# Expert stage of an mLSTM + MoE + FFN kernel: four token buffers, one transfer per stored expert, stores and loads in different pairs, expert numbers read together

## The chip, the cores and the metric

One core of a Trainium2 chip runs one program. The metric is the device time of one execution in microseconds (us), lower is better; the kernel before has a median of 905.33 us over 3 runs (903.1 to 905.97).

## What is computed

The reference chains three layers over 3072 tokens (4 batches of 768) of width 320:

```python
# 1. gated linear recurrence, 8 heads of width 40, 768 steps
m_new = max(f + m, i);  C = exp(f+m-m_new) * C + exp(i-m_new) * v k^T;  n = ... + exp(i-m_new) * k
y = sigmoid(o) * (C q) / max(|n.q|, 1)
# 2. mixture of 8 experts, one expert per token
e = argmax(x @ w_gate);  out = softmax(x @ w_gate)[e] * (relu(x @ w1[e]) @ w2[e])     # 320 -> 1024 -> 320
# 3. feed-forward layer
out = max(h, 0.01 h) @ w_out,  h = x @ w_in                                           # 320 -> 2048 -> 320
```

All inputs and outputs are float32.

## The kernel before, in words

The program is written engine by engine (SP, POOL, ACT, DVE, PE), each a list of instructions with semaphore waits. It has four stages.

**Recurrent stage** (about 36 to 238 us). 24 steps of 128 positions of one batch each; results go to the DRAM tensor `d_x`. Beside it, weights are loaded and split: a unit (one expert, or one half of the FFN, numbered 0 to 9 by the kernel) is loaded in float32 into one of the two halves of `stage`, squared on ACT (L636) for a scale, and written as a high and a low float16 part into `slotA`/`slotB` (ACT L651 the high part, DVE L925 the low part), five pieces (k = 0 to 4) each. Units are split in the order 2, 3, 0, 1, 4, 5, 6, 7, 8, 9. Units 0 and 1 stay in slots 0 and 1, where the experts are used; 2 to 7 are stored to DRAM (`d_wA`, `d_wB`) and read back into slots 0 and 1 when their turn comes; 8 and 9 are the FFN and stay in slots 2 and 3. ACT also writes zeros into `xreg`, the 128 x 7680 accumulator of the expert outputs, in five copies (L673) between steps 10 and 13.

**Routing stage** (about 238 to 270 us). DVE computes for each token its expert and its place, giving 31 **pairs**: a pair is 128 tokens of one expert. Tables go to SBUF: `tab_exp` (the expert of each pair), `idq` (token indices of each pair), and others.

**Expert stage** (about 270 to 541 us). For each pair p:

- POOL gathers the 128 token rows from `d_x` into `xt` by an indirect DMA (`fetch`, L580 to L586). There are two buffers, so fetch p waits for `xs_done`, the ACT copy of pair p-2.
- DVE scales the rows (`x_scale`, L1138 to L1154), ACT casts them (`x_cast`, L755 to L761, inc `xs_done`), PE transposes them (`x_turn`, L1414 to L1419), ACT and DVE make the high and low halves (`x_high` L739, `x_low` L1159, inc `m_xl`).
- PE computes the first product, 64 matmuls (`h_product`, L1429), ACT and DVE the halves of its relu (`h_high` L745, `h_low` L1164, inc `m_hl`), PE the second product, 24 matmuls (`y_product`, L1463), and DVE adds it to `xreg` with the token's gate (`y_gate` L1170, `y_add` L1181).

PE's order in pair p is h_product(p), y_product(p-1), x_turn(p+2). Slot 0 or 1 is chosen by a branch on the expert's number, which PE reads from the table with a register load just before each product (`expert`, L1473 and L1474):

```python
            def pair(p, i):
                h_product(p, i, expert(p))
                y_product(p - 1, 1 - i, expert(p - 1))
                x_turn(p + 2, i)
```

Pairs from 3 on run in `Fori` loops of two pairs per pass (L1501). They are interrupted where `PAIR_SCALE` asks for the sums of squares of a unit (`sums`, L1359, matmuls at L1370 and L1366, which wait for the unit's squares on ACT) and at pair 25 for a token table (L1523).

The weight work goes on beside the pairs, by tables keyed by p: `PAIR_SQ` (squares, ACT), `PAIR_SCALE` (scale, PE and DVE), `PAIR_HI` (high parts, ACT), `PAIR_LO` (low parts, DVE), `PAIR_STORE`. The last one, in `keep` (L763), makes ACT, at the end of its pair, wait for the low parts of unit x, issue two stores (L732, L733) and then the four loads of unit x+2 (L722 to L726). SP issues the loads of unit 5 (L325 to L334) once fetch 1 has landed (L458), then reads stored experts back (L466, L468) as slots 0 and 1 come free.

**FFN stage** (from about 541 us): dense, 6 groups of 512 tokens.

## Time and profile before

| | |
|---|---|
| median of 3 runs | 905.33 us |
| the profiled execution | 907.68 us, its span 906.0 us, mean granted TensorE clock 0.965 |
| PE busy | 768.4 us (85%) |
| DVE, ACT, POOL busy | 553.2 (61%), 388.5 (43%), 149.4 us (16%) |
| chain that ended last | PE 51%, DVE 17%, DMA 11%, issue 8%, ACT 6% |

"Issue" is time in which an engine waited for nothing that the profile shows. The row of the granted clock has ten-percent digits for 40 slices of 22.65 us each; it is 9 except in slices 11 and 12 (7 and 6) and one at the very end, and 9 stands for full or nearly full clock. A matmul row's duration overlaps the next one's start by about 0.16 us, so a gap printed as 0 between two groups of matmuls is one in which PE lost nothing.

### The profile page before, as it was taken

The numbers are of one execution on the slowest core, as the hardware profiler recorded it, in microseconds if no ns is written. First come the engines' busy times: TensorE is split into PE (matmuls) and PEld (weight loads), VectorE is DVE, ScalarE is ACT, GpSimd is POOL, SyncE is SP. The second block draws the span as 40 slices with busy tenths as digits, with TensorE's granted clock in tenths as the row PEclk, the third lists the DMA queues.
The fourth block names the chain that finished last, engine by engine and source line by source line (L and its number), as shares of the span: only waits on it lengthen the run. The fifth ranks groups of instructions, "written<-read, shape, count | busy, mean of one in ns | idle before, by whom it ended". The sixth has DMA issues, their size and how long they took to land.

```text
span 906.0 us, 17730 instructions
## 1 busy us (share of the span) xinstructions
PE 768.4 (85%) x6449; PEld 560.8 (62%) x6450; DVE 553.2 (61%) x1430; ACT 388.5 (43%) x711; POOL 149.4 (16%) x198
## 2 busy tenths in 40 slices
PE   0769888888538888999989989999999899999994
PEld 0668777777427676777778865555555455555552
DVE  7657997789676655664557665545455455454341
ACT  2336456556314555545555213343343433433432
POOL 4133343444221110101111000010010000100101
PEclk9989999999769999999999999999999999999998
DMA  4798599882023794295822000000000000000000
GB/s 113 197 240 228 177 326 307 225 259 86 23 68 113 265 371 138 93 331 212 280 82 81 1 3 1 1 30 1 1 30 1 9 22 0 30 0 0 30 1 29
DMA packets 49790, 99.79 MB, mean 110 GB/s; under 512 B 7694, under 2 KB 38094, under 8 KB 46638
## 3 DMA queue, kind: packets, MB, share of 16 engines
q1 hardware_dynamic: 40030, 67.72, 24.6%
q10 hardware_dynamic: 7040, 22.02, 7.3%
q0 software_dynamic: 2640, 9.01, 3.0%
q8 instruction: 46, 0.75, 0.3%
q14 instruction: 34, 0.28, 0.1%
HBM read 74.85 MB, written 23.89 MB: 109 GB/s over the span
## 4 chain that ended last, share of the span: by engine, by line
PE 51%; DVE 17%; DMA 11%; issue 8%; ACT 6%; SPq 3%; ACTq 1%; DVEq 1%; POOL 0%; POOLq 0%
PE bank L1429 21%; PE bank L1561 12%; PE bank L1463 8%; DMA stage<-wA 2%; DMA d_x<-slotA 2%; DMA d_x<-og 2%; DMA slotB<-v_in 2%; ACT stage L798 2%; PE bank L1309 2%; PE bank L1334 2%; DVE qk L1249 2%; DVE slotB L925 1%; DVE stage L1244 1%; DVE slotA L925 1%; DVE sxt L1224 1%
## 5 line engine op out<-in xcount | busy, mean ns | idle before, releaser
L1429 PE MATMUL bank<-stage,slotA 128*128 128x512 f16 x768 | 181.5, 379 | 0.0
L1561 PE MATMUL bank<-slotB,dec 128*128 128x320 f16 x768 | 160.5, 301 | 18.0 <-DVE qk L1249 13.2
L1244 DVE TENSOR_TENSOR stage<-bank,stage 128x512 f32<-128x512 f32 x96 | 66.4, 692 | 109.0 <-ACT stage L798 100.1
L1429 PE MATMUL bank<-qbd,slotA 128*128 128x128 f16 x1984 | 121.0, 224 | 7.7 <-issue 7.7
L1429 PEld LDWEIGHTS bank<-qbd,slotA 128*128 128x128 f16 x1984 | 117.5, 100 | 9.6 <-issue 9.2
L1429 PEld LDWEIGHTS bank<-stage,slotA 128*128 128x128 f16 x768 | 75.3, 98 | 74.4 <-issue 0.3
L1561 PEld LDWEIGHTS bank<-slotB,dec 128*128 128x128 f16 x768 | 73.3, 98 | 69.6 <-DVE qk L1249 23.8
L1561 PE MATMUL bank<-slotB,qk 128*128 128x320 f16 x384 | 115.5, 301 | 0.0
L1463 PE MATMUL bank<-slotB,emov 128*128 128x320 f16 x496 | 102.3, 299 | 13.4 <-issue 11.9
L798 ACT ACTIVATE stage<-bank 128x512 f32<-128x512 f32 x96 | 57.4, 598 | 130.6 <-PE bank L1429 128.8
L1249 DVE TENSOR_TENSOR qk<-stage,dec 128x512 f16<-128x512 f32 x96 | 66.3, 691 | 52.0 <-ACT dec L802 52.0
L802 ACT CAST dec<-stage 128x512 f16<-128x512 f32 x96 | 59.3, 618 | 75.5 <-DVE stage L1244 74.8
L603 POOL DMA_INDIRECT out<-stage,tok_i x24 | 23.7, 986 | 379.2 <-ACT stage L815 375.2
L1164 DVE SCALAR_TENSOR_TENSOR esta<-bank,emov 128x512 f16<-128x512 f32 x62 | 41.6, 688 | 55.9 <-ACT emov L745 55.9
L745 ACT ACTIVATE emov<-bank 128x512 f16<-128x512 f32 x62 | 35.9, 596 | 92.0 <-PE bank L1429 62.6
L1463 PE MATMUL bank<-slotB,esta 128*128 128x320 f16 x248 | 74.2, 299 | 0.9 <-issue 0.9
L584 POOL DMA_INDIRECT num<-d_x,idq x31 | 32.3, 1042 | 223.7 <-ACT qk L761 201.2
L683 ACT ACTIVATE dec<-bank 128x384 f32<-128x384 f32 (+1 forms) x72 | 32.7, 454 | 80.7 <-PE bank L1301 80.7
L1463 PEld LDWEIGHTS bank<-slotB,emov 128*128 128x128 f16 x496 | 46.0, 98 | 33.4 <-issue 16.9
L932 DVE TENSOR_TENSOR dec<-bank,dec 128x384 f32<-128x384 f32 (+1 forms) x72 | 36.4, 506 | 19.3 <-PE bank L1309 13.4
L1561 PEld LDWEIGHTS bank<-slotB,qk 128*128 128x128 f16 x384 | 37.8, 98 | 14.8
L925 DVE SCALAR_TENSOR_TENSOR slotA<-stage,wsc,slotA 128x1024 f16<-128x1024 f32 (+1 forms) x30 | 41.7, 1392 | 0.3
(255 smaller groups left out, 1227.7 us busy)
## 6 DMA issues: line engine op xcount, KB each, us to landing
stage<-wB SPq DMA_DIRECT2D x6, 1280.0 KB, 10.0
slotA<-d_wA SPq DMA_DIRECT2D x6, 1280.0 KB
slotB<-d_wB SPq DMA_DIRECT2D x6, 1280.0 KB, 8.3
stage<-wA SPq DMA_DIRECT2D x6, 1024.0 KB
d_wA<-slotA ACTq DMA_DIRECT2D x4, 1280.0 KB, 5.1
d_wB<-slotB ACTq DMA_DIRECT2D x4, 1280.0 KB, 10.9
stage<-wB ACTq DMA_DIRECT2D x4, 1280.0 KB, 21.9
qk<-qkT SPq DMA_DIRECT2D x12, 360.0 KB
```

The source lines that it names most:

```text
L683: a.activation(dec[i][:, 0:w], psE[i][:, 0:w], ACT.Exp).then_inc(d_done, 1)
L745: a.activation(hh[i][:, q * 512:(q + 1) * 512], bank[2 * i + q][:, :], ACT.Relu).then_inc(m_hh, 1)
L798: a.activation(ft[f % 2], bank[f % 2][:, :], ACT.Copy, scale=0.01).then_inc(f_t, 1)
L802: a.copy(fhi[f % 2], fgl[f % 2]).then_inc(f_hi, 1)
L925: v.scalar_tensor_tensor(o_, x, sc, h_, ALU.mult, ALU.subtract).then_inc(lo_done, 1)
L932: v.tensor_tensor(dec[i][:, 0:w], psS[i][:, 0:w], dec[i][:, 0:w], ALU.mult).then_inc(p_done, 1)
L1164: v.scalar_tensor_tensor(hl[i][:, q * 512:(q + 1) * 512], bank[2 * i + q][:, :], 0.0, hh[i][:, q * 512:(q + 1) * 512], ALU.max, ALU.subtra ...
L1244: v.tensor_tensor(fgl[f % 2], bank[f % 2][:, :], ft[f % 2], ALU.max).then_inc(f_g, 1)
L1249: v.tensor_tensor(flo[f % 2], fgl[f % 2], fhi[f % 2], ALU.subtract).then_inc(f_lo, 1)
L1429: ins = t_.matmul(pf, a[:, col:col + P], x(k), start=(q == 0), stop=(q == len(ops) - 1))
L1463: ins = t_.matmul(bank[4 + i][:, 0:DM], x[i][:, f * P:(f + 1) * P], slotB[s][:, c0:c0 + DM], start=(f == 0 and q == 0), stop=(f == NF - 1 ...
L1561: ins = t_.matmul(bank[4 + q][:, 0:DM], x[f % 2][:, q * P:(q + 1) * P], slotB[2 + f // NF][:, c0:c0 + DM], start=(f == 0 and z == 0), stop ...
```

## The change

1. `xt` gets four buffers (`NX = 4`; buffers 2 and 3 are the `og` tiles): four fetches go out at once, and fetch p waits for the ACT copy of pair p-4. SP's load of unit 5 now waits for fetch 3.
2. Slots A and B become one tile per slot and `d_wA`/`d_wB` one tensor `d_w`; a unit stored from ACT is one DMA instead of two.
3. Stores stay in `PAIR_STORE`, loads get a table of their own, `PAIR_LOAD`; they are never in the same pair. Squares, scales, high and low parts of units 6 to 9 move to later pairs, with two low parts in pairs 14, 24, 26, 27 and 28.
4. PE reads both expert numbers of a pair before h_product.
5. `xreg` is zeroed in one ACT copy in the routing stage instead of five in the recurrent stage.
6. Ten warming matmuls (128 x 384, L1488's kind) are put between x_turn(0) and x_turn(1).

```diff
-        xt_landed = [sem(f"xt_landed{i}") for i in range(2)]
+        xt_landed = [sem(f"xt_landed{i}") for i in range(NX)]
-        xt = [num[i][:, :, :].rearrange("p h d -> p (h d)")[:, 0:DM] for i in range(2)]
+        xt = [num[i][:, :, :].rearrange("p h d -> p (h d)")[:, 0:DM] for i in range(2)] + [og[i][:, :] for i in range(2)]
...
-            sp.wait_ge(xt_landed[1], 16)
+            sp.wait_ge(xt_landed[NX - 1], 16)
             sp.wait_ge(lo_done, lows_until(1))
             load_A(5)
...
-                if p >= 2:
-                    pool.wait_ge(xs_done, p - 1)
+                if p >= NX:
+                    pool.wait_ge(xs_done, p - NX + 1)
...
-                if (st, at) in ZEROS:
-                    n = ZEROS[st, at]
-                    a.copy(xreg[:, n * ZW:(n + 1) * ZW], zero[:, :].broadcast_to([P, ZW])).then_inc(y_zero, 1)
...
-            act.wait_ge(y_zero, len(ZEROS))
-            a.copy(ytouch[:, :], zero[:, :]).then_inc(m_y, 1)
+            a.copy(xreg[:, :], zero[:, :].broadcast_to([P, NST * DM])).then_inc(m_y, 1)
...
             def load_unit(x):
                 h = x % 2
+                act.wait_ge(lo_done, lows_until(x - 2))
...
             def store_unit(x):
                 act.wait_ge(lo_done, lows_until(x))
-                act.dma_start(d_wA[x - 2], slotA[SLOT[x]][:, :]).then_inc(stored[x], 16)
-                act.dma_start(d_wB[x - 2], slotB[SLOT[x]][:, :]).then_inc(stored[x], 16)
+                act.dma_start(d_w[x - 2], slot[SLOT[x]][:, :]).then_inc(stored[x], 16)
...
                 if p in PAIR_STORE:
-                    x = PAIR_STORE[p]
-                    store_unit(x)
-                    load_unit(x + 2)
+                    store_unit(PAIR_STORE[p])
+                if p in PAIR_LOAD:
+                    load_unit(PAIR_LOAD[p])
...
             x_turn(0, 0)
+            for _ in range(WARM // 2):
+                t_.matmul(bank[3][:, 0:GH * P], identb[:, :], maskb[:, :], start=True, stop=True)
             x_turn(1, 1)
...
             def pair(p, i):
-                h_product(p, i, expert(p))
-                y_product(p - 1, 1 - i, expert(p - 1))
+                now, before = expert(p), expert(p - 1)
+                h_product(p, i, now)
+                y_product(p - 1, 1 - i, before)
                 x_turn(p + 2, i)
...
-PAIR_SCALE = {3: 5, 7: 6, 11: 7, 21: 8}
+PAIR_SCALE = {3: 5, 9: 6, 13: 7, 23: 8}
...
-PAIR_STORE = {2: 4, 4: 5, 11: 6, 16: 7}
+PAIR_STORE = {2: 4, 4: 5, 13: 6, 17: 7}
+PAIR_LOAD = {3: 6, 6: 7, 14: 8, 18: 9}
```

The squares of units 6 to 9 (`PAIR_SQ`) were in pairs 5-6, 9-10, 14-15, 19-20 and are now in 6-7, 8 and 11, 16-17, 20-21.

How the PE order changes, from the end of h_product to y_product in a static pair (a pair outside the loops). Before, the expert's number is read between the two products:

```order
L1429 MATMUL bank<-qbd,slotA 128x128 x63
L1450 UNCONDITIONAL_BRANCH
L1474 TENSOR_LOAD tab_exp
L1474 ISA x2
L1468 REGISTER_ALU [waits m_hl]
L1468 COMPARE_AND_BRANCH
L1459 ISA
L1463 MATMUL bank<-slotB,emov 128x320 [waits wB_landed0]
```

After, both reads stand between x_turn of the pair ahead and h_product, and nothing but the branch is left between the products:

```order
L1414 MATMUL bank<-ident,qk 128x128 [waits m_xl,xs_done]
L1414 MATMUL bank<-ident,qk 128x128 x2
L1469 TENSOR_LOAD tab_exp
L1469 ISA x2
L1469 TENSOR_LOAD tab_exp
L1469 ISA x2
L1443 REGISTER_ALU [waits m_hl,m_xl]
L1443 COMPARE_AND_BRANCH
L1433 ISA
L1424 MATMUL bank<-qbd,slot 128x128 [waits wA_landed0]
```

```order
L1445 UNCONDITIONAL_BRANCH
L1463 REGISTER_ALU [waits m_hl]
L1463 COMPARE_AND_BRANCH
L1454 ISA
L1458 MATMUL bank<-slot,emov 128x320 [waits wB_landed0]
```

One register load and its two register instructions moved from the second place to the first, in every pair from 1 to 28.

ACT's order around the store of unit 6, before (end of pair 11; `qk`, `qbd` and `emov` are the tiles of x_cast, x_high and h_high):

```order
L739 CAST qbd<-bank 128x384 [waits m_h,mtr]
L732 DMA d_wA<-slotA 128x5120 [waits lo_done]
L733 DMA d_wB<-slotB 128x5120
L722 DMA stage<-wA 128x2x1024
L725 DMA stage<-wA 64x1024 x2
L726 DMA stage<-wB 128x8x320
L745 ACTIVATE emov<-bank 128x512 [waits m_h] x2
```

After (end of pairs 13 and 14):

```order
L734 CAST qbd<-bank 128x384 [waits m_h,mtr]
L728 DMA d_w<-slot 128x10240 [waits lo_done]
L740 ACTIVATE emov<-bank 128x512 [waits m_h] x2
L650 ACTIVATE slot<-stage,wsc 128x1024
L650 ACTIVATE slot<-stage,wsc 128x4x320
L755 ACTIVATE qk<-num,sxs 128x320 [waits mtr,xs_scale]
L756 ACTIVATE qk<-num,sxs 128x64
L734 CAST qbd<-bank 128x384 [waits m_h,mtr]
L718 DMA stage<-wA 128x2x1024 [waits lo_done]
L721 DMA stage<-wA 64x1024 x2
L722 DMA stage<-wB 128x8x320
```

The four loads moved one pair behind the store, with a full pair of ACT work between them.

## Rows read from the trace of the kernel before

**Rows 1.** Expert stage: start:end, length, busy PE, PEld, DVE, ACT, POOL, clock, DMA, GB/s.

```profile
281.64:525.31 243.67, 220.01 (x2692) 187.53 (x2692) 145.68 (x346) 123.08 (x218) 26.64 (x26) 0.98 0.51 174
```

**Rows 2.** PE in order of time, an undisturbed pair: start, length, instruction, idle before.

```profile
356.28 3.74 PE L1429 MATMUL bank<-qbd,slotA 128*128 128x128 f16 x64
360.38 0.44 PE L1463 MATMUL bank<-slotB,emov 128*128 128x320 f16 x2 [0.37 <-issue]
...
363.65 0.49 PE L1419 MATMUL bank<-ident,qk 128*128 128x128 f32 x3
363.98 3.74 PE L1429 MATMUL bank<-qbd,slotA 128*128 128x128 f16 x64
```

**Rows 3.** What PE waited for from 281 to 526 us: total, times, longest.

```profile
PE bank L1463 <- issue: 12.2, 25, 1.7
PE bank L1429 <- issue: 7.3, 7, 1.3
PE bank L1370 <- ACT xw L636: 2.8, 2, 2.3
PE bank L1366 <- ACT xw L636: 0.6, 1, 0.6
```

**Rows 4.** PE's sequencer (PEldq): the register loads of the whole run (ns min/median/max), then 358.5 to 361 us.

```profile
L1474 PEldq TENSOR_LOAD <-tab_exp x62: 296/303/1148, 269.3 to 536.0; - x62
...
L1448 PEldq COMPARE_BRANCH  x1: 174/174/174, 358.9 to 358.9; - x1
...
L1474 PEldq TENSOR_LOAD <-tab_exp x1: 313/313/313, 359.2 to 359.2; - x1
...
L1468 PEldq ALU_OP  x1: 44/44/44, 360.1 to 360.1; - x1
```

**Rows 5.** PE's sequencer, last instruction before the h_product of 363.98 and of 413.76 us.

```profile
L1438 PEldq FUSED_REGOPS  x1: 37/37/37, 362.7 to 362.7; - x1
...
L1438 PEldq FUSED_REGOPS  x1: 37/37/37, 413.3 to 413.3; - x1
```

**Rows 6.** PE in order of time around the sums of unit 6, ahead of pair 7.

```profile
334.95 0.39 PE L1370 MATMUL bank<-sq,onesf 128*128 128x5 f32 x2 [2.32 <-ACT xw L636]
336.32 5.37 PE L1429 MATMUL bank<-qbd,slotA 128*128 128x128 f16 x64 [0.98 <-issue]
```

**Rows 7.** PE in order of time, the next pair (8), first pass of a loop body.

```profile
347.26 3.23 PE L1429 MATMUL bank<-qbd,slotA 128*128 128x128 f16 x55 [1.11 <-issue]
...
353.24 0.30 PE L1463 MATMUL bank<-slotB,emov 128*128 128x320 f16 x1 [1.73 <-issue]
```

**Rows 8.** Start of the expert stage in order of time: POOL, DVE and PE.

```profile
267.70 1.21 POOL L584 DMA_INDIRECT num<-d_x,idq  x1 [2.91 <-ACT qk L761]
...
275.24 0.49 DVE L1150 TENSOR_REDUCE sxt<-num 128x1 f32<-128x320 f32 x1 [4.03 <-DMA num<-d_x,idq]
...
270.55 4.76 PE L1429 MATMUL bank<-qbd,slotA 128*128 128x128 f16 x64 [0.45 <-issue]
279.06 0.77 PE L1496 MATMUL bank<-qbd,state 128*128 128x31 bf16 x23 [3.74 <-DVE vv L1111]
```

**Rows 9.** ACT after the issues of pair 2, then its longest wait for a load (unit 8's squares, pair 14).

```profile
306.68 1.09 ACT L745 ACTIVATE emov<-bank 128x512 f16<-128x512 f32 x2 [8.78 <-issue]
...
408.19 1.06 ACT L636 ACTIVATE xw<-stage 128x1024 bf16<-128x1024 f32 x1 [5.47 <-DMA stage<-wA]
```

**Rows 10.** DMA issues by engine, with KB and us to landing: whole run (ACT), 265 to 345 us (SP).

```profile
stage<-wB ACTq DMA_DIRECT2D x4, 1280.0 KB, 21.9
...
stage<-wB SPq DMA_DIRECT2D x1, 1280.0 KB, 11.0
```

**Rows 11.** ACT: the five zero copies, and its idle time ahead of the first x_cast.

```profile
L673 ACT COPY xreg<-zero x5: 1462/1462/1462, 121.6 to 146.4; 128x1536 f32<-128x1536 f32 x5
...
266.15 0.56 ACT L760 ACTIVATE qk<-num,sxs 128x320 f32<-128x320 f32 x1 [16.63 <-DVE sxs L1154]
```

**Rows 12.** DVE: the low parts, from the page's costliest groups.

```profile
L925 DVE SCALAR_TENSOR_TENSOR slotA<-stage,wsc,slotA 128x1024 f16<-128x1024 f32 (+1 forms) x30 | 41.7, 1392 | 0.3
```

More of the change, by code:

```diff
@@ L80, in build @@
         d_wl = dram("d_wl", (BH, NC), F32)
-        d_wA = dram("d_wA", (NE, P, 5 * FE), F16)
-        d_wB = dram("d_wB", (NE, P, NF * 2 * DM), F16)
+        d_w = dram("d_w", (NE, P, 5 * FE + NF * 2 * DM), F16)
         d_x = dram("d_x", (NTOK, DM), F32)
-        slotA = [sb(f"slotA{i}", [P, 5 * FE], F16) for i in range(4)]
-        slotB = [sb(f"slotB{i}", [P, NF * 2 * DM], F16) for i in range(4)]
+        slot = [sb(f"slot{i}", [P, 5 * FE + NF * 2 * DM], F16) for i in range(4)]
+        slotA = [t[:, 0:5 * FE] for t in slot]
+        slotB = [t[:, 5 * FE:] for t in slot]
         SA, SB_ = 3 * FE, NF * DM
@@ L199, in build @@
         xs_chain, xs_done, mtr, m_xh, m_xl = sem("xs_chain"), sem("xs_done"), sem("mtr"), sem("m_xh"), sem("m_xl")
-        yg_done, xs_scale, y_zero = sem("yg_done"), sem("xs_scale"), sem("y_zero")
+        yg_done, xs_scale = sem("yg_done"), sem("xs_scale")
         m_h, m_hh, m_hl, m_o, m_y = sem("m_h"), sem("m_hh"), sem("m_hl"), sem("m_o"), sem("m_y")
@@ L339, in store_A @@
                 sp.wait_ge(lo_done, lows_until(x, 3))
-                sp.dma_start(d_wA[x - 2], slotA[SLOT[x]][:, :]).then_inc(stored[x], 16)
+                sp.dma_start(d_w[x - 2, :, 0:5 * FE], slotA[SLOT[x]][:, :]).then_inc(stored[x], 16)
             def store_B(x):
                 sp.wait_ge(lo_done, lows_until(x))
-                sp.dma_start(d_wB[x - 2], slotB[SLOT[x]][:, :]).then_inc(stored[x], 16)
+                sp.dma_start(d_w[x - 2, :, 5 * FE:], slotB[SLOT[x]][:, :]).then_inc(stored[x], 16)
             def load(c, b):
@@ L463, in _ @@
                 last = sp.value_load(tab_last[0:1, e - 2:e - 1], min_val=0, max_val=NPAIR)
-                sp.wait_ge(stored[e], 32)
+                sp.wait_ge(stored[e], stores(e))
                 sp.wait_ge(m_h, 2 * (last + 1))
-                sp.dma_start(slotA[e % 2][:, :], d_wA[e - 2]).then_inc(wA_landed[e % 2], 16)
+                sp.dma_start(slotA[e % 2][:, :], d_w[e - 2, :, 0:5 * FE]).then_inc(wA_landed[e % 2], 16)
                 sp.wait_ge(m_o, last + 1)
-                sp.dma_start(slotB[e % 2][:, :], d_wB[e - 2]).then_inc(wB_landed[e % 2], 16)
+                sp.dma_start(slotB[e % 2][:, :], d_w[e - 2, :, 5 * FE:]).then_inc(wB_landed[e % 2], 16)
         @block.gpsimd
@@ L580, in fetch @@
             def fetch(p):
-                if p >= 2:
-                    pool.wait_ge(xs_done, p - 1)
-                g.indirect_dma_start(out=xt[p % 2], out_offset=None, in_=d_x,
+                if p >= NX:
+                    pool.wait_ge(xs_done, p - NX + 1)
+                g.indirect_dma_start(out=xt[p % NX], out_offset=None, in_=d_x,
                                      in_offset=bass.IndirectOffsetOnAxis(ap=idq[:, p:p + 1], axis=0)
-                                     ).then_inc(xt_landed[p % 2], 16)
-            for p in range(2):
+                                     ).then_inc(xt_landed[p % NX], 16)
+            for p in range(NX):
                 fetch(p)
@@ L594, in _ @@
                     pool.wait_ge(w[i], 16)
-            for p in range(2, NPAIR):
+            for p in range(NX, NPAIR):
                 fetch(p)
@@ L750, in jobs @@
                     if k == 0 and x >= NS + 1:
-                        act.wait_ge(stored[x - 2], 32)
+                        act.wait_ge(stored[x - 2], stores(x - 2))
                     high(x, k)
@@ L759, in x_cast @@
                     act.wait_ge(mtr, p - 1)
-                a.activation(xsc[i][:, 0:DM], xt[i][:, 0:DM], ACT.Copy, scale=sxs[:, i:i + 1])
-                a.activation(xsc[i][:, DM:3 * P], xt[i][:, 2 * P:DM], ACT.Copy, scale=sxs[:, i:i + 1]).then_inc(xs_done, 1)
+                a.activation(xsc[i][:, 0:DM], xt[p % NX][:, 0:DM], ACT.Copy, scale=sxs[:, i:i + 1])
+                a.activation(xsc[i][:, DM:3 * P], xt[p % NX][:, 2 * P:DM], ACT.Copy, scale=sxs[:, i:i + 1]).then_inc(xs_done, 1)
             def keep(p):
                 if p in PAIR_STORE:
-                    x = PAIR_STORE[p]
-                    store_unit(x)
-                    load_unit(x + 2)
+                    store_unit(PAIR_STORE[p])
+                if p in PAIR_LOAD:
+                    load_unit(PAIR_LOAD[p])
             x_cast(0, 0)
@@ L1138, in x_scale @@
             def x_scale(p, i):
-                dve.wait_ge(xt_landed[i], 16 * (p // 2 + 1))
+                dve.wait_ge(xt_landed[p % NX], 16 * (p // NX + 1))
                 if p >= 2:
@@ L1593, in _ @@
             f_second(NGR - 1, 2 * NF - 1)
-ZW = NST * DM // 5
+NX = 4
 WARM = 20
@@ L1672, in scale_of, with stores @@
     return min(x, 8)
+def stores(x):
+    return 32 if x < 4 else 16
 def loads_until(x):
```

16 lines of the change are left out of this document (7 added, 9 removed), and 8 rows, old and new, of the table PAIR_LO.

## The prediction

> **What bounds the kernel now.** I read the chain by line first (the page's fourth part): PE leads, and L1429 and L1463 stand high in it, the products of the expert stage and, for L1429, of the FFN too. The change touches the expert stage, so next came the busy time in that stretch [rows 1]: from the start of h_product(1) to that of h_product(30) 243.67 us, PE busy 220.0, DVE 145.7, ACT 123.1, granted clock 0.98. That is 29 periods of 8.40 us. Then PE in order of time [rows 2]: an undisturbed pair runs from 356.28 to 363.98, 7.70 us. In it h_product takes 3.74 us, of which the last 0.16 overlap the next group, y_product comes 4.10 after h_product's start instead of 3.58, and y_product to x_turn to h_product lose nothing. So one undisturbed pair is 7.18 us of matmuls and 0.52 us of a hole between the products, which the profile calls issue (0.37 plus the hidden 0.16). PE's waits [rows 3] say that this is the pattern: 25 times, 12.2 us in all. The sequencer [rows 4] shows what fills it: the closing branch of h_product at 358.9, the register load of the expert's number at 359.2, its register work until about 359.9, and the second branch at 360.1 to 360.3. The sequencer was only about 1 us ahead of the array, and this takes 1.5. Neither ACT nor DVE is in that hole. The rest of the distance from 7.70 to 8.40 is in a few places: the sums of squares [rows 3, 6], two stalls in the middle of products [rows 7], and slow passes while transfers are dense. Ahead of the stretch stands one wait for a gather [rows 8].
>
> 29 periods of 7.18 are 208.2, so PE loses 35.5 us in the stretch. The estimates below are parts of these 35.5, but for the start.
>
> **The change, part by part.**
>
> *Both reads ahead of h_product: gain.* The hole closes if the sequencer can reach y_product's first matmul before h_product ends. Of the 1.5 us from 358.9 to 360.38, the load and its followers take about 0.75 (359.2 to 359.9 and the small gap behind). Without them the matmul is issued at about 359.6, and h_product ends at 359.86: nothing is lost. I added the hole (gap plus 0.16) over the 29 places from PE in order of time: 14.7 us, which is the 12.2 of [rows 3], less 2.7 that lie within a y_product, plus 0.5 put down to a late y_add and 29 x 0.16. Four of the 29 have other parts (0.9 to 1.5 us each while transfers run, when a load takes up to 1148 ns [rows 4]). I take 13.0; ends 0 and 14.7.
>
> *The same: cost.* A second load, 0.75 us, now stands ahead of h_product, in each of 28 pairs. What hides it is the sequencer's lead over the array, built up in y_product. It is 1.24 us before the h_product of 363.98 and 0.46 before that of 413.76 [rows 5], about 0.1 of it needed. The first hides the second load wholly, the second leaves 0.4 open. I take a loss of 0.1 a pair over 24 pairs within loops, 2.4 us; 2.0 more for the few pairs in which a load is slow; and 0.7 each at pairs 3 and 25, where a matmul group just before leaves no lead: together 5.8, ends 0 and 21 (28 x 0.75).
>
> The Trainium skill (DMA: Bandwidth & Descriptors, Latency and other measured facts) gives a register load a floor of about 600 ns; that speaks against this edit, since two of them would then be 0.3 us each dearer than in this trace, an estimate from that page of 7 us over 24 pairs. The trace's median of 303 ns disagrees, and the sum goes by it.
>
> *Sums of squares later than their squares: gain.* Ahead of pairs 7, 11 and 21 PE waits for ACT's last square (2.8 + 0.6 us [rows 3]), and as its sequencer has then no lead, the loop entry behind costs another 0.98 [rows 6] and the like. From the end of x_turn to h_product it is 3.7 us at pair 7 (332.63, which is 334.95 less 2.32, to 336.32), and by the same reading 2.1 and 2.2 at the other two (a wait of about 0.55, 0.4 of sums, 1.15 of loop entry), 7.9 in all. Now the squares end two pairs before their sums, the sequencer runs through, and 0.2 us of matmuls each stay. With the second read in the way I take 6.5; ends 3.4 (the waits alone) and 7.3. After two of the three the h_product runs slow, 5.37 us instead of 3.74 [rows 6], with a granted clock between 1.2 and 2.4 GHz in that stretch; PE had idled for over 2 us before. With no idle time there I take 2.5 of the 3.3 us back; ends 0 and 3.3.
>
> *Stalls inside products.* The two of pair 8 [rows 7] come in the first pass of a loop body, 5 to 10 us after a read-back was issued. The first passes now lie at pairs 3, 9, 13 and 23; at 9 no load of ACT's is in flight any more, at 13 a store starts. I take 1.5 of the 2.84 us; ends -1.5 and 2.8.
>
> The Trainium skill (Runtime: NRT & Kernel Launch, Instruction fetch mechanics) says that a taken branch whose target is outside the fetched window stalls for a fetch. By it these stalls would come with every new loop body wherever it lies, and this term would be 0. In the trace the steady passes show none, with the branch at 174 ns [rows 4]; whether first passes always stall, one trace doesn't tell.
>
> *Four buffers.* Fetch 2 waits for the first x_cast, is issued at 267.70 and holds DVE until 275.24, and so the gate rows, for which PE waits 3.74 us [rows 8]. With four buffers fetches 2 and 3 go out before 267. DVE is free from 271.2 on (275.24 less 4.03); x_scale and the three gate rows take 3.8 us, so PE waits until about 275.2 or, with the ten warming matmuls in front of x_turn(1), 275.6, instead of 279.06. Gain 3.4 with a little for the slow h_product(0), 4.76 us [rows 8]; ends 1.5 and 5. Later fetches were never waited for, so the buffers bring nothing more. SP's load of unit 5 goes out 3 us later behind fetch 3; alone in its queue it lands in 11.0 us [rows 10], by about 284, and its first squares come at about 282.6 with the other tensor, which is ahead in the queue: covered.
>
> *Stores and loads apart.* ACT's end of pair 2 keeps h_high(3) waiting for 8.78 us [rows 9], yet PE's y_product(3) is a period away, and it showed in no wait of PE. ACT is the busy part here with 123 of 244 us, so it catches up. I cost it at 0. One store fewer is one issue of 0.4 us fewer, four times, beside PE: 0. Loads now come without a store ahead in their queue; with one they took 21.9 us, without it SP's took 11.0 [rows 10].
>
> *Zeroes.* Five copies of 1462 ns [rows 11] leave ACT in steps 10 to 13, where ACT idles anyway; one of about 7 us enters ahead of the first x_cast, where ACT idles for 16.6 us [rows 11]. Cover stays 9 us. 0 on both sides, ends -0.5 and 1.
>
> *Crowding at the end.* Pair 23 now has the scale of unit 8, a low part and the token table on DVE; pairs 24 and 26 to 28 have two low parts of 1.39 us [rows 12]. DVE's 145.7 us busy [rows 1] less 29 low parts of 1.39 is 3.6 us a pair, about 4.4 with the register loads between its instructions, so with two parts 7.2, just a period. A lag of up to 5 us is harmless, since y_product(p) comes a period after h_low(p) can start. Cost 1; ends 0 and 4.
>
> Sum: 13.0 - 5.8 + 6.5 + 2.5 + 1.5 + 3.4 - 1.0 = 20.1. From the profiled 907.68 that gives 887.6. The median of the runs shown is 2.35 lower, so I forecast **885.3 us**.
>
> **Rivals.**
>
> *The read only moves.* If the lead ahead of h_product is mostly as short as before 413.76, each pair loses about 0.45 there: 10.8 instead of 2.4. For it: the faster pairs give the lead less time. Against it: 1.24 at 363.98. Then 20.1 - 8.4 = 11.7 gained, **893.6**.
>
> *ACT waits for a late load, mildly.* Units 7, 8 and 9 are now loaded at the end of pairs 6, 14 and 18, and squared from pairs 8, 16 and 20 on, some 8 us later; before it was over 20. A wait of 5.47 us for a load cost PE nothing [rows 9]. With loads landing some 3 us beyond what ACT's slack bears, 3 x 2.3 = 7 us are lost: **892**.
>
> *The same, whole: slower.* If a load needs 22 us as before [rows 10], because it was the dense read-backs and not the store ahead that made it slow, ACT stands 14 us in each of three pairs. 5 of them are slack and 9 hold up h_high and with it PE: 27 us lost against 20 gained, **912**. It decides from a landing time of about 13 us on; at 20 us the gain is gone.
>
> *It doesn't do what it says.* The hole is kept by something else that ends there, say the wait on the slot's load, and x_turn's side pays: 13 - 0 turns to nothing, and what is left of the sum is 7 less the unforeseen, in the worst case no change, **904**.
>
> **How the numbers follow.** Chances: the forecast 0.60, own range 878 to 891; the read only moves 0.22; late loads mildly 0.08; wholly 0.05; nothing done 0.05. The range of 8 in 10 runs from 876 to 898: it takes in the first three cases and the bounds of the terms as far as they are likely together. A change of 0.3% (2.7 us) is about what these runs can tell from none. Faster by more: the first three cases and a little of the last, 0.91; within it 0.04; slower 0.05.
>
> **What would show it.** Right: y_product starts 3.6 us after h_product with no gap, undisturbed periods of 7.2 to 7.4 us, x_turn to h_product in under 0.6 us, no wait on L1370's counterpart, the gate matmuls by 276 us, h_product(30) at about 505 instead of 525.3. Wrong: gaps of 0.3 us and more ahead of h_product in most pairs (first rival); ACT waiting for `stage` in pairs 8, 16 or 20, with PE waits for the high parts behind it (second and third); DVE behind by more than 5 us at pair 28, or a longer stretch from y_product(28) to the FFN, which I expect unchanged at 15 us.

## The result, and the profile after

The changed kernel took **890.23 us** (median of four runs, 889.34 to 890.42), against 904.22 for the kernel before beside it: ratio 0.985, interval 0.9817 to 0.9876. Six more runs of it in a later set (called a_again below) gave 888.62 against 903.37, ratio 0.983, 0.9804 to 0.9856. It is faster by 14 to 15 us; I had forecast 885.3, 20 less than the 905.33 that the kernel before had in its first three runs. The profiled execution of after has 890.42 us and a span of 888.7, where before had 907.68 and 906.0.

The expert stage first, from the start of h_product(1) to that of h_product(30): the windows of the kernel after, with the columns of [rows 1].

```profile
279.12:508.31 229.19, 215.11 (x2692) 185.38 (x2693) 145.55 (x344) 123.65 (x216) 26.02 (x23) 0.99 0.53 184
```

Before, h_product(30) starts at 525.47; the window of [rows 1] ends two matmuls earlier, so its length is 243.83 us rather than 243.67. Against that the stretch is 14.6 us shorter: PE stands idle 14.1 us in place of 23.7, and is busy 5.1 us less. Most of the 5.1 is no saving of work: the last 0.16 us of a matmul group, counted as busy ahead of a hole, hides behind the next group where there is none, and some 22 holes are gone (about 3.5 us, an estimate). The rest is the clock, 0.99 in place of 0.98 on the mean. What follows the stretch is the same, 380.4 us against 380.5 (in every kernel run here it was 380.3 to 380.7). So the rest of the 17.3 us between the two profiles is the start, 2.5 us earlier.

PE in order of time in the kernel after, a pair in which sums stand ahead of h_product (unit 6's, now ahead of pair 9):

```profile
348.36 0.49 PE L1414 MATMUL bank<-ident,qk 128*128 128x128 f32 x3
348.68 0.28 PE L1365 MATMUL bank<-sq,onesf 128*128 128x5 f32 x2
348.83 3.75 PE L1424 MATMUL bank<-qbd,slot 128*128 128x128 f16 x64
352.41 0.43 PE L1458 MATMUL bank<-slot,emov 128*128 128x320 f16 x2
```

L1424 is h_product, L1458 y_product, L1414 x_turn, L1365 the sums. No row has a gap in brackets, y_product comes 3.58 us after h_product's start (4.10 in [rows 2]), and the sums cost nothing where they cost 3.7 us ahead of pair 7 [rows 6]. Twelve of the 29 periods are now 7.16 to 7.17 us and six more 7.20 to 7.34, as against 7.70. These signs are there, then. Two others are not: h_product(30) starts at 508.3 and not at 505, and x_turn to h_product is not always under 0.6 us. PE's waits from 281 to 526 us (total, times, longest) say where a part of the hole went.

```profile
PE bank L1424 <- issue: 12.1, 9, 3.0
PE bank L1458 <- issue: 2.2, 4, 0.9
PE bank L1535 <- DVE yinv L1224: 1.5, 2, 0.9
PE bank L1458 <- DVE esta L1159: 0.7, 1, 0.7
PE bank L1458 <- DVE xreg L1176: 0.4, 1, 0.4
```

Ahead of y_product the issue waits fell from 12.2 to 2.2 us [rows 3]; ahead of and inside h_product they rose from 7.3 to 12.1. Not 0.1 us a pair, as I had them, but a few long ones: 297.03 (1.76 us), 307.34 and 313.11 (below), 327.09 (1.13), 394.81, 425.32 (1.55) and 472.09 (1.55). Around the two longest, the gaps of PE, and then PE's sequencer (ns min/median/max): its register loads from 300 to 310 us, what it did behind them, and its register loads of the whole run:

```profile
307.34 3.58 PE L1424 MATMUL bank<-qbd,slot 128*128 128x128 f16 x61 [2.98 <-issue]
313.11 0.48 PE L1424 MATMUL bank<-qbd,slot 128*128 128x128 f16 x3 [2.19 <-issue]
```

```profile
L1469 PEldq TENSOR_LOAD <-tab_exp x2: 1021/1332/1643, 302.0 to 303.4; - x2
...
L1430 PEldq EVENT_SEMAPHORE  x1: 51/51/51, 305.3 to 305.3; - x1
L1443 PEldq ALU_OP  x1: 44/44/44, 306.7 to 306.7; - x1
...
L1469 PEldq TENSOR_LOAD <-tab_exp x62: 296/304/1643, 267.1 to 518.8; - x62
```

The two register loads ahead of pair 4 took 1021 and 1643 ns, 2.7 us in place of 0.6 by the median. That is not the whole hole: the loads and their followers were through at 305.4, the last semaphore that h_product(4) needs had been given at 299.0, and still the sequencer's next instruction came at 306.7, 1.35 us later. Three more of the long gaps stand behind slow loads: 327.09 (1328 and 947 ns), 394.81 (927 ns) and 425.32 (902 and 1089 ns). Ahead of 297.03 and 472.09 both loads took 305 to 314 ns; there a small group of matmuls stands just before (sums, token table), the sequencer has no lead, and the gap is 1.76 and 1.55 us where the kernel before, with one read, had 0.84 and 0.78. The windows show what else ran:

```profile
297.00:307.00 10.00, 7.33 (x91) 6.22 (x91) 7.41 (x22) 5.36 (x8) 1.81 (x2) 1.00 0.93 350
307.00:319.00 12.00, 9.38 (x98) 7.25 (x99) 5.88 (x12) 4.54 (x7) 1.31 (x1) 0.86 0.99 306
319.00:327.00 8.00, 6.97 (x88) 5.86 (x85) 5.13 (x13) 2.79 (x6) 1.77 (x2) 1.00 0.96 329
327.00:349.00 22.00, 21.91 (x278) 19.12 (x279) 10.91 (x30) 14.57 (x27) 1.89 (x2) 1.00 0.95 330
```

The transfers moved 306 to 350 GB/s with a DMA share of 0.93 to 0.99. But from 327 to 349 they were as dense, and PE was busy 21.9 of 22 us. So density alone doesn't make a hole. All loads of over 600 ns lie in such dense stretches, in pair 6 too, which is a later pass; why those loads and not others stays open.

The stall at 313.11 stands inside the straight matmuls of pair 4's h_product, with no load and no branch in it. For this one the trace has more: among the packets of the DMA queues there is a kind called "instruction", 16 KB each in queue q8. These rows of the DMA view (packets, MB, share in the window) are of windows of 0.1 us, the kernel after at 273.4 and at 310.6, the kernel before at 344.9:

```profile
q8 instruction: 1, 0.02, 82.0%
...
q8 instruction: 1, 0.02, 61.6%
...
q8 instruction: 1, 0.02, 69.6%
```

The first took 1.31 us and PE, idle from 272.8, went on at 276.04; the second took 0.99 and PE went on at 313.11; the third took 1.11 and PE went on at 347.26 [rows 7]. A fourth starts at 304.35 and the sequencer goes on at 306.74, which is the 1.35 us above. In the fourteen profiles of this document, from 262 to 530 us, PE's sequencer stands still for more than 0.6 us inside one group of matmuls, with no semaphore to wait for, 23 times, and each time it goes on 2.3 to 3.0 us after such a packet started. So I read these stalls as waits for a block of code; that the blocks of q8 are PE's is read from this timing. Not every block is waited for: of 21 in the expert stage of the kernel after, PE stood at two.

ACT is the other half of the picture. Its rows at the loads of unit 7, and its longest issue wait of the stage:

```profile
335.17 0.38 ACTq L718 DMA_DIRECT2D stage<-wA  x1
...
335.71 1.30 ACTq L721 DMA_DIRECT2D stage<-wA  x2
337.10 0.58 ACTq L722 DMA_DIRECT2D stage<-wB  x1
337.73 1.08 ACT L740 ACTIVATE emov<-bank 128x512 f16<-128x512 f32 x2 [1.80 <-issue]
```

In [rows 9] ACT stood idle for 8.78 us where it issued loads right behind stores. About 1.1 of these passed before the first issue, which waits for the low parts; from there (299.02) to the end of the last (306.63) it is 7.6 us. Here ACT idles 1.80, from the first issue to the end of the last it is 2.5, and the loads land in 12.7 us in place of 21.9 [rows 10]. ACT never waits for them, so the second and third rival are out.

### The profile page after: what moved, and what is told of

Same layout as the page of the kernel before. It is cut to its first block, busy times and chain, and to the rows that moved or that the text cites. A ratio compares the mean times of both kernels' runs of the same rounds, so it can differ in the third digit from the quotient of the medians.

```text
span 888.7 us, 17741 instructions
## 1 busy us (share of the span) xinstructions
PE 765.5 (86%) x6459; PEld 560.0 (63%) x6460; DVE 553.8 (62%) x1430; ACT 389.6 (44%) x706; POOL 151.1 (17%) x198
## 4 chain that ended last, share of the span: by engine, by line
PE 61%; DVE 16%; DMA 7%; issue 7%; ACT 4%; SPq 3%; POOL 1%; DVEq 0%; ACTq 0%; POOLq 0%
PE bank L1424 25%; PE bank L1559 13%; PE bank L1458 11%; PE bank L1304 2%; DMA d_x<-slot 2%; DVE slot L920 2%; PE bank L1329 2%; DMA d_x<-og 2%; ACT stage L793 2%; DVE qk L1244 2%; DVE sxt L1219 1%; PE bank L1414 1%; ACT stage L810 1%; DVE stage L1239 1%; DMA vv<-v_in 1%
## 5 line engine op out<-in xcount | busy, mean ns | idle before, releaser
L1424 PE MATMUL bank<-stage,slot 128*128 128x512 f16 x768 | 181.3, 379 | 0.0
L1559 PE MATMUL bank<-slot,dec 128*128 128x320 f16 x768 | 160.5, 301 | 18.1 <-DVE qk L1244 13.2
L1424 PE MATMUL bank<-qbd,slot 128*128 128x128 f16 x1984 | 117.8, 221 | 13.4 <-issue 13.4
L1424 PEld LDWEIGHTS bank<-qbd,slot 128*128 128x128 f16 x1984 | 113.7, 99 | 16.7 <-issue 16.4
L1424 PEld LDWEIGHTS bank<-stage,slot 128*128 128x128 f16 x768 | 75.2, 98 | 74.1
L1559 PEld LDWEIGHTS bank<-slot,dec 128*128 128x128 f16 x768 | 73.3, 98 | 69.8 <-DVE qk L1244 23.8
L1559 PE MATMUL bank<-slot,qk 128*128 128x320 f16 x384 | 115.3, 300 | 0.0
L1458 PE MATMUL bank<-slot,emov 128*128 128x320 f16 x496 | 103.2, 302 | 3.4 <-issue 2.2
L740 ACT ACTIVATE emov<-bank 128x512 f16<-128x512 f32 x62 | 36.9, 596 | 89.8 <-PE bank L1424 88.0
L920 DVE SCALAR_TENSOR_TENSOR slot<-stage,wsc,slot 128x1024 f16<-128x1024 f32 (+2 forms) x50 | 74.6, 1502 | 0.4
L1458 PE MATMUL bank<-slot,esta 128*128 128x320 f16 x248 | 74.7, 301 | 0.0
L1159 DVE SCALAR_TENSOR_TENSOR esta<-bank,emov 128x512 f16<-128x512 f32 x62 | 42.4, 689 | 43.3 <-ACT emov L740 42.8
L1458 PEld LDWEIGHTS bank<-slot,emov 128*128 128x128 f16 x496 | 47.3, 99 | 21.8 <-issue 4.8
L927 DVE TENSOR_TENSOR dec<-bank,dec 128x384 f32<-128x384 f32 (+1 forms) x72 | 36.4, 505 | 19.1 <-PE bank L1304 13.2
## 6 DMA issues: line engine op xcount, KB each, us to landing
stage<-wB ACTq DMA_DIRECT2D x4, 1280.0 KB, 12.7
```

The costliest lines, as they stand in the source:

```text
L740: a.activation(hh[i][:, q * 512:(q + 1) * 512], bank[2 * i + q][:, :], ACT.Relu).then_inc(m_hh, 1)
L920: v.scalar_tensor_tensor(o_, x, sc, h_, ALU.mult, ALU.subtract).then_inc(lo_done, 1)
L927: v.tensor_tensor(dec[i][:, 0:w], psS[i][:, 0:w], dec[i][:, 0:w], ALU.mult).then_inc(p_done, 1)
L1159: v.scalar_tensor_tensor(hl[i][:, q * 512:(q + 1) * 512], bank[2 * i + q][:, :], 0.0, hh[i][:, q * 512:(q + 1) * 512], ALU.max, ALU.subtra ...
L1424: ins = t_.matmul(pf, a[:, col:col + P], x(k), start=(q == 0), stop=(q == len(ops) - 1))
L1458: ins = t_.matmul(bank[4 + i][:, 0:DM], x[i][:, f * P:(f + 1) * P], slotB[s][:, c0:c0 + DM], start=(f == 0 and q == 0), stop=(f == NF - 1 ...
```

## The experiments

All are timed in five rounds, beside runs of the kernel before on the same chip (its medians were 904.46, 904.10 and 903.37 us in the three sets). The a_ kernels are edits of the kernel after, the b_ kernels of the kernel before. "Stage" is the time from h_product(1) to h_product(30) in the profile of each. It is the better measure of an edit in the stage, because the start of h_product(1) lay anywhere from 272.5 to 281.6 us, and part of that comes from work ahead of the changed code (the first gather of tokens was issued at 259.48 us in the kernel after and at 256.29 in a_nowarm). It has a spread too: the same kernel, run as after and as a_again, has 229.19 and 231.65, so differences under 2.5 us in it say nothing. The three sets ran on three chips, and medians are best compared within a set, or by their ratios.

**a_oneread: the second read undone.** The kernel after, with one read ahead of each product.

```diff
-                now, before = expert(p), expert(p - 1)
-                h_product(p, i, now)
-                y_product(p - 1, 1 - i, before)
+                h_product(p, i, expert(p))
+                y_product(p - 1, 1 - i, expert(p - 1))
```

> The changed kernel with item 4 undone: each expert number is read just before its product, as before. Theory 1 (the hole between the products is the register read, and the second read ahead of h_product is mostly hidden): the holes of 0.3 to 0.5 us come back in some 25 pairs and the slow reads are no longer two in a row; about 9 us slower than the changed kernel, 899 us. Rival (the read only moves; the change gained by its new schedule of stores, loads and squares): within 3 us of the changed kernel, 888 to 893 us.

892.04 us (889.89 to 897.35), ratio 0.988 (0.9851 to 0.9915); stage 235.16. The time is in the rival's range and 7 us under Theory 1's. Its waits of PE, 281 to 526 us:

```profile
PE bank L1458 <- issue: 9.6, 24, 1.0
PE bank L1424 <- issue: 4.4, 5, 1.6
PE bank L1458 <- DVE esta L1159: 3.8, 5, 1.4
PE bank L1534 <- DVE yinv L1224: 1.5, 2, 0.9
```

That is 19.3 us of waits against 16.9 in the kernel after: the holes were there, as before. The waits leave out the 0.16 us hidden at each hole, and here are some 19 holes more, about 3 us; with them it is 5.4, and the stage is 3.5 to 6.0 us longer than in a_again and the kernel after. The medians of the whole kernel say 1.8 to 3.4. So with the new tables the second read is worth 2 to 6 us, less than Theory 1 had it, and more than the waits alone show.

**b_reads: the second read alone.** The kernel before with the same three lines the other way.

> The kernel before with item 4 alone. Theory 1: about 8 us faster than before, 896 us, with undisturbed pairs of 7.2 us instead of 7.7 and the waits for squares ahead of pairs 7, 11 and 21 still there. Rival: within 3 us of before, 902 to 906 us.

904.74 us (901.27 to 908.41), ratio 1.001 (0.9991 to 1.0028); stage 243.60 against 243.83. Nothing at all, though the holes go. PE's waits in it, and then its rows at the sums ahead of pair 7 and the clock behind them:

```profile
PE bank L1429 <- issue: 9.4, 10, 2.5
PE bank L1429 <- DVE qbd L1159: 5.5, 3, 1.9
PE bank L1370 <- ACT xw L636: 3.8, 2, 2.9
PE bank L1429 <- DVE esta L1164: 1.2, 1, 1.2
PE bank L1366 <- ACT xw L636: 1.0, 1, 1.0
PE bank L1463 <- issue: 0.9, 3, 0.4
```

```profile
335.42 0.39 PE L1370 MATMUL bank<-sq,onesf 128*128 128x5 f32 x2 [2.85 <-ACT xw L636]
337.57 5.24 PE L1429 MATMUL bank<-qbd,slotA 128*128 128x128 f16 x64 [1.76 <-DVE qbd L1159]
```

```profile
337.50:343.00 5.50, 5.43 (x66) 5.27 (x67) 1.28 (x6) 0.76 (x2) 0.00 (x0) 0.71 0.68 237
```

The issue waits ahead of y_product are gone (0.9), and those ahead of h_product grew. New is a wait for x_low (L1159) behind each of the three sums. And five h_products of the stage take 5.2 to 5.4 us in place of 3.74, where the kernel before has two: each stands behind 1.76 us or more without matmuls, and the granted clock was 0.71 on the mean in this one, between the levels of 1.2 and 2.4 GHz. A faster pair meets the same late ACT, waits longer for it, and pays again in clock.

**a_oldtab: the old tables.** The kernel after with before's PAIR_SQ, PAIR_SCALE, PAIR_HI, PAIR_LO and PAIR_STORE, and the loads behind the stores.

```diff
...
-PAIR_LOAD = {3: 6, 6: 7, 14: 8, 18: 9}
+PAIR_LOAD = {2: 6, 4: 7, 11: 8, 16: 9}
```

> The changed kernel with the tables of before: store and load of a unit in the same pair (2, 4, 11, 16), squares one pair ahead of their sums. Theory 1: the waits ahead of pairs 7, 11 and 21 come back, some 5 to 7 us slower than the changed kernel, 896 us, and ACT shows holes of 5 to 8 us for issuing. Rival (keeping stores and loads apart matters for little, as PE does not wait for ACT): the waits come back in the profile but the time is within 3 us, 888 to 893 us.

905.92 us (900.09 to 911.86), ratio 1.002 (0.9995 to 1.005); stage 243.62. Both expectations missed: with all tables undone the whole gain is gone. ACT ahead of pair 7 in this kernel, then PE there, in order of time:

```profile
330.50 1.27 ACT L635 ACTIVATE xw<-stage 128x1280 bf16<-128x1280 f32 x1
331.67 0.19 ACT L635 ACTIVATION_READ_ACCUMULATOR xw<-stage 128x1 f32 x1
331.76 0.55 ACT L755 ACTIVATE qk<-num,sxs 128x320 f32<-128x320 f32 x1
332.22 0.33 ACT L756 ACTIVATE qk<-num,sxs 128x64 f32<-128x64 f32 x1
332.45 0.46 ACT L734 CAST qbd<-bank 128x384 f16<-128x384 f32 x1
```

```profile
331.91 0.59 PE L1365 MATMUL bank<-sq,onesf 128*128 128x5 f32 x2 [2.85 <-ACT xw L635]
334.06 5.56 PE L1424 MATMUL bank<-qbd,slot 128*128 128x128 f16 x64 [1.56 <-DVE qbd L1154]
```

The three last squares of a unit stand in the pair ahead of its sums, and x_high (L734) is queued behind them on ACT. So PE waits for the last square, then, once the sums are through, for x_high and x_low, and runs the next h_product with the clock down: 2.85 + 1.56 + 1.82 = 6.2 us at this place. The pairs that end in the sums took 12.4, 10.7 and 10.7 us and those behind 9.0, 8.7 and 8.8, against 7.17: some 17 us, with what else lies in them.

**a_joined and a_oldsq: squares or loads.** Two causes could lie behind a_oldtab, since it undid both. a_joined has the new tables and the loads right behind the stores; a_oldsq has the old tables with the loads apart.

```diff
+PAIR_LOAD = {2: 6, 4: 7, 13: 8, 17: 9}     (a_joined)
+PAIR_LOAD = {3: 6, 6: 7, 12: 8, 17: 9}     (a_oldsq, with before's five tables)
-PAIR_LOAD = {3: 6, 6: 7, 14: 8, 18: 9}
```

> The kernel after, its squares, sums, scales and halves where it has them, but the loads put back right behind the stores, in the same pair (PAIR_LOAD = {2: 6, 4: 7, 13: 8, 17: 9}). Theory A (squares: in the kernel after with the old tables the three pairs that end in the sums take 12.4, 10.7 and 10.7 us and the ones behind them 9.0, 8.7 and 8.8, against 7.17, because ScalarE does three 1280-wide squares in the pair right ahead of the sums): this kernel stays within 3 us of the kernel after, 890 to 893 us, and TensorE waits at no sums for a square. Theory B (queues: ScalarE is held 8.7 us in pair 4 while its loads wait behind the store, and everything after that is late): most of the 15 us comes back, 899 to 905 us, with waits of L1424 for L1154.

> The kernel after with the old tables for squares, scales, highs, lows and stores, and only the loads apart from the stores, a pair after each of them or two (PAIR_LOAD = {3: 6, 6: 7, 12: 8, 17: 9}). Theory A (squares right ahead of the sums): the three places keep what they cost, some 4.5 to 6 us each, less at the first, so 899 to 905 us. Theory B (queues): 890 to 895 us, since ScalarE is never held behind a store.

a_oldsq: 908.26 us (903.96 to 912.35), ratio 1.004 (1.002 to 1.0069); stage 245.42. a_joined: 894.9 us (890.7 to 896.58), ratio 0.988 (0.9848 to 0.9912); stage 234.89. Neither lies in a range of mine: a_oldsq is 3 us above Theory A's and a_joined 2 us above, between it and Theory B's 899. The larger part follows Theory A, the tables of squares and halves. But the loads are not free either, 4.7 to 6.3 us by the medians and 3 to 6 by the stage. Pair 17 of a_joined, ACT and then PE:

```profile
418.94 0.34 ACTq L728 DMA_DIRECT2D d_w<-slot  x1
419.32 1.86 ACTq L718 DMA_DIRECT2D stage<-wA  x1
421.22 2.74 ACTq L721 DMA_DIRECT2D stage<-wA  x2
424.00 1.53 ACTq L722 DMA_DIRECT2D stage<-wB  x1
425.57 1.09 ACT L740 ACTIVATE emov<-bank 128x512 f16<-128x512 f32 x2 [5.05 <-issue]
```

```profile
427.89 5.37 PE L1424 MATMUL bank<-qbd,slot 128*128 128x128 f16 x64 [2.19 <-DVE esta L1159]
```

ACT needs 6.6 us from the store's issue to the last load's end, 6.2 of them for the four loads (5.1 to 6.4 in the four places of this kernel, 2.5 to 3.0 in the kernel after). h_high (L740) waits for it, h_low (L1159) waits for h_high, and PE waits 2.19 us for h_low and then runs slow.

**b_sq: the tables alone.** The kernel before with the new five tables and nothing else (its loads stay behind its stores).

> The kernel before with the new tables of squares, scales, highs, lows and stores, and nothing else: one read of a number ahead of each product, loads right behind their stores, two token buffers, two transfers per store. Theory A (the last squares stood directly ahead of the sums): in the kernel before the pairs that end in the sums take 11.7, 9.9 and 9.8 us and the ones behind them 9.2, 8.8 and 7.7, against 7.7, 10.5 us over in all, and these go: 892 to 896 us against 904. Theory C (the squares cost this much only together with the second read, which makes TensorE fast enough to overtake ScalarE): 6.5 us as I put it in the prediction or less, 898 to 902 us.

892.89 us (889.15 to 896.49), ratio 0.988 (0.9848 to 0.9919); stage 233.24. That is 10.5 us less than the kernel before beside it, as Theory A had it; Theory C falls. The five tables move together, so that it is the squares and not the high and low parts rests on the rows: the waits for a last square (3.4 us in [rows 3]) and the two slow h_products are gone from this trace. In the kernel before the six periods that end in the three sums or follow them were 10.8 us over 7.70 in all; here the six are 0.4 over. The two stalls of pair 8 [rows 7] are gone too, and pairs 14, 15 and 18 are 3.2 us longer.

With b_sq there are four kernels with the new tables, by reads and by loads (median, then stage):

| | loads behind the stores | loads apart |
|---|---|---|
| one read ahead of each product | 892.89, 233.24 (b_sq) | 892.04, 235.16 (a_oneread) |
| both reads together | 894.90, 234.89 (a_joined) | 890.23 and 888.62, 229.19 and 231.65 (after, a_again) |

b_sq also lacks the small parts of the change, priced below. Moving the loads alone, or the read alone, brings nothing that can be told from zero; only the two together bring 2 to 6 us.

**a_nx2, a_rest, a_nowarm, a_again: the start and the small parts.** a_nx2 is the kernel after with `NX = 2`. a_rest has besides two transfers per store and the five old zero copies. a_nowarm leaves out the ten matmuls between the first two x_turns, whose output nobody reads. a_again is the kernel after itself.

```diff
             x_turn(0, 0)
-            for _ in range(WARM // 2):
-                t_.matmul(bank[3][:, 0:GH * P], identb[:, :], maskb[:, :], start=True, stop=True)
             x_turn(1, 1)
```

> The kernel after with two token buffers in place of four (NX = 2). If the four buffers carry a part of my 3.4 us for the start and the buffers, 1 to 3 us slower, 891 to 893 us, with x_scale waiting for a landing; rival: GpSimd's fetches were early enough with two (its longest waits are for the cast, not the other way), 0 within the measurement, 889.5 to 891.

> The kernel after without the ten matmuls between the first two x_turns. If they keep the clock for h_product(0) and for the gate matmuls: h_product(0) takes 4.8 us in place of 3.74 as before, and the time is 1 us more, 890.5 to 892. Rival: they only fill a wait for VectorE, h_product(0) is not on the path that sets the start of pair 1 (the routing's wait on L1106 is), so 889.5 to 890.8.

> The kernel after with two token buffers, two transfers per store and the five zero copies of the kernel before: what then is left of the change is the tables, the loads apart, the reads together and the ten matmuls. My sum had 3.4 us for the start and the buffers and 0 for the transfers: then 892 to 894. After the run with two buffers the other reading is likelier: all three are worth nothing together, 887 to 891, the same as the kernel after beside it.

> The kernel after, unchanged, beside the other three. 889.5 to 891 us if its four runs stood for it, and the kernels without the ten matmuls or with two buffers were really faster; 886 to 889 if these differences are those from one set of runs to the next, and then nothing but the tables and the loads can be told from zero.

| kernel | median us | range | ratio to before, interval |
|---|---|---|---|
| a_again | 888.62 | 886.18 to 890.29 | 0.983, 0.9804 to 0.9856 |
| a_nx2 | 887.55 | 886.86 to 890.82 | 0.981, 0.9782 to 0.9844 |
| a_rest | 888.93 | 886.34 to 892.56 | 0.984, 0.9809 to 0.9871 |
| a_nowarm | 885.77 | 883.75 to 890.91 | 0.980, 0.9765 to 0.9834 |

Four buffers, the merged store and the single zero copy are worth nothing that can be measured. a_nx2 and a_nowarm came out below both of their ranges, and the kernel after itself was 1.6 us faster in a_again than in its first four runs: from set to set that much is chance. The ten matmuls don't help, and seem to cost about 3 us: a_nowarm ran in another set than a_again, and the intervals overlap. PE's rows at the start, of the kernel after and of a_nowarm:

```profile
268.38 3.74 PE L1424 MATMUL bank<-qbd,slot 128*128 128x128 f16 x64 [0.76 <-issue]
272.45 0.37 PE L1493 MATMUL bank<-qbd,state 128*128 128x31 bf16 x8 [0.32 <-DVE vv L1106]
276.04 0.56 PE L1493 MATMUL bank<-qbd,state 128*128 128x31 bf16 x15 [3.22 <-issue]
279.12 5.28 PE L1424 MATMUL bank<-qbd,slot 128*128 128x128 f16 x64 [0.49 <-issue]
```

```profile
265.19 6.19 PE L1424 MATMUL bank<-qbd,slot 128*128 128x128 f16 x64 [0.38 <-issue]
272.54 0.28 PE L1491 MATMUL bank<-qbd,state 128*128 128x31 bf16 x5 [0.71 <-issue]
```

With them h_product(0) is fast (3.74) and the gate matmuls stall 3.22 us on issue; without them h_product(0) is slow (6.19) and the gate matmuls stall 0.71. The stall is the wait for the block of code that starts at 273.46; in a_nowarm that block starts at 269.57, and in the kernel before at 275.96, where PE waits for DVE until 279.06 anyway. From the first gather to h_product(1) the two kernels are alike, 19.0 us in a_nowarm, 19.1 in a_again and 19.6 in the kernel after. What a_nowarm gains lies in the stage, 226.44 us, and the one part that a_best shares is pair 4, 9.1 and 8.9 us in place of 11.3 in the kernel after and a_again and 11.6 in a_reuse. That they shift where the code blocks end is my guess; no run tests it.

**a_reuse and a_best: fewer reads.** a_reuse keeps the number of the first pair of a loop pass in its register for the second pair's y_product, three reads in place of four. a_best is a_reuse and a_nowarm together.

```diff
-                now, before = expert(p), expert(p - 1)
+                now = expert(p)
+                before = held[0] if i == 0 and held[0] is not None else expert(p - 1)
+                held[0] = now if i == 1 else None
```

> The changed kernel, with the second pair of each loop pass taking its 'before' from the register that the first pair read: three reads per two pairs instead of four. Theory 1 with its new part (what is left on the side of h_product is the reads that take 0.9 to 1.6 us each while transfers are dense, two in a row): one to three of these doubles are halved, 1 to 3 us faster than the changed kernel, 888 us. Rival (the holes there are code fetches and not reads): no difference, 890 us.

> The kernel after without the ten matmuls between the first two x_turns, and with three reads for two pairs in place of four. If the two gains of the single runs add (4.5 and 2.7 us): 882 to 884.5 us, against 889.5 to 891 for the kernel after beside it. Rival: both are a later or an earlier start of the stage by chance, and the kernel stands where each stood alone, 885 to 888.

a_reuse: 887.56 us (883.59 to 888.55), ratio 0.980 (0.977 to 0.9826). a_best: **883.1 us** (881.42 to 885.82), ratio 0.978 (0.9751 to 0.9807), stage 224.91. The latter is 5.5 us below the kernel after beside it, its slowest run faster than that one's fastest. That a_best is faster is shown, and it lies in the range for gains that add. Whether each edit has its share isn't: a_reuse and a_nowarm ran in other sets, and against a_again's 888.62 they are 1.1 and 2.9 us faster, with intervals that overlap. For the same reason a_reuse doesn't decide between slow reads and code.

## Why the prediction was right, and where its sum was wrong

The direction, the size within its range and the likeliest case held; 890.23 lies in the forecast's own range, 5 us above the number. That it came so near is in part luck: 5 us from a term that I had put at nothing made up for others that I had put too high. By its terms:

- *Both reads ahead of h_product, +13.0 - 5.8.* Mis-sized: 7.2 forecast, 2 to 6 with the new tables and the loads apart (a_oneread), 0 with the new tables and the loads behind the stores (b_sq to a_joined) and 0 with the old tables (b_reads). The hole was read rightly and it closed: -10 us of issue waits ahead of y_product. But I took the other waits as fixed. They are not, since a faster PE comes earlier to what ACT, DVE and the sequencer deliver when they do. And the second read's cost is not 0.1 us a pair but sits in gaps of 0.6 to 1.8 us ahead of six h_products: L1424's issue waits grew by 4.8 us from [rows 3], and by 7.7 from a_oneread, though 3.5 of its 12.1 us are waits for code. The parts for slow loads and for pairs 3 and 25 were right in kind (0.92 and 0.77 us at the latter two). The first rival named the right place and the wrong pattern. The Trainium skill (DMA: Bandwidth & Descriptors, Latency and other measured facts) sets about 600 ns as a floor for a register load; the median here is 304 ns as before [rows 4], and 600 is passed seven times, up to 1643 ns, in stretches of 314 to 385 GB/s.
- *Sums later than their squares, +6.5, and the slow h_product behind them, +2.5.* Right in kind, a little small: 9.0 forecast, 10.5 measured with the tables alone (b_sq). All that these places cost in the kernel before went, 10.4 of the 10.8 us around them; I had taken a part off for the second read, which b_sq doesn't have. In the kernel after they carry 11.0 us with the loads behind the stores (a_oldtab to a_joined), and 18 to 20 with the loads apart (a_oldsq to the kernel after): the places that hold PE up take back what any other part gains.
- *Stores and loads apart, 0.* Wrong: 5 us with the new tables and the second read (a_joined). The step that failed is that the late ACT "showed in no wait of PE", "so it catches up". That was true with PE at 8.4 us a pair and not at 7.2. With the old tables they bring nothing (a_oldsq against a_oldtab), and with the new ones and one read 0.9 us, which is within the noise (b_sq against a_oneread).
- *Stalls inside products, +1.5.* About right in sum, 1.2 us, and not as I had it. The two of pair 8 went (2.84 us; 0.35 is left, at 360.09). Those of pair 4 grew from 2.2 us (0.95 in y_product, and 1.27 ahead of h_product, where a branch took 1714 ns and a packet of code had started 0.6 us before it) to 3.5 (1.35 and 2.19). The Trainium skill (Runtime: NRT & Kernel Launch, Instruction fetch mechanics) has a fetch stall for each branch target outside the fetched window, by which this term was 0. The trace agrees for the branch of 1714 ns, where 174 is usual [rows 4]. It differs for the body at pair 9, entered with no gap (348.83), and for the stalls in straight code, which no branch begins. Whether the transfers hold these packets up isn't settled: the one at 310.63 took 0.99 us, and so did the one at 473.07, where 24 GB/s moved and PE lost nothing. How long a packet was asked for before it started can't be seen, and no run took the transfers away.
- *Four buffers, +3.4.* Wrong: 0 (a_nx2, a_rest). The gate matmuls did begin earlier, 272.45 in place of 279.06, and then waited 3.22 us for a block of code, and h_product(1) came only 2.5 us earlier, slow. Of these 2.5, 2.1 lie ahead of the first gather (259.48 in place of 261.62). I had named the wait for DVE and not what is late next. The ten matmuls stood in my sum only as "a little"; they bring nothing.
- *Zeroes and the merged store, 0; crowding, -1.0.* The first two hold (a_rest). L1458's waits for DVE come to 1.1 us, 0.4 of them in the stage, and the tail is unchanged, as said.

The terms are not independent, so they are best summed along one path of runs (of three sets, so to 1 or 2 us): the tables alone take the kernel before from 903.4 to 892.9 us, the second read with the start and the small parts from there to 894.9 (a_joined; no gain, and the ten matmuls in it), and the loads apart from there to 888.6 or 890.2. That is the 14 to 15 us measured.

## What to carry to other kernels

Price a removed wait not by its length but by what the engine meets next: here 12 us of holes between products gave 0 us alone, because the engine then stood longer where the slower engine's queue decided. Look for the places where small dependent work (a cast that PE needs within the pair) is queued behind long work with no deadline (squares that are needed two pairs later); moving the squares and what hangs on them by a pair or two was worth more than everything else in this change. And an engine that is "busy half the time" has no slack that can be counted on once the pair shortens: ask again after each gain.

## What the runs showed of the hardware

- Four load issues of ACT take longer right behind a store: 5.1 to 6.4 us from the first issue to the end of the last in the four places of a_joined, against 2.5 to 3.0 where the same loads stand alone (the kernel after). ACT idled 5.05 us at pair 17 and 8.60 at pair 4, where 2.4 of them passed ahead of the store.
- A 16 KB packet of the kind "instruction" in queue q8 takes 0.9 to 1.5 us, and all 23 holes of over 0.6 us in PE's straight code in the fourteen profiles end 2.3 to 3.0 us after one started. The longest was 4.17 us (a_oldsq, gate matmuls). Of the 21 such packets in the stage of the kernel after, 19 cost nothing.
- Register loads of PE's sequencer: 304 ns by the median, 1021 and 1643 ns at 302 to 304 us of the kernel after, beside 350 GB/s. Yet from 327 to 349 us at 330 GB/s PE lost next to nothing.
- The length of a hole doesn't tell by itself whether the next h_product runs at a lowered clock. At the same place (behind the token table's matmuls) it took 5.37 us after 1.59 us of hole in a_again, and 3.74 after 1.55 in the kernel after; and at pair 3 of both it took 3.75 after 1.85 and 1.76.
